# Seven block products for eight in the second dense layer, in tiles of 512 tokens

## The chip, the cores and the metric

The kernel runs on one core of one Trainium2 chip. The metric is the device time of one execution in microseconds (us). The engines are named as in the profile: PE does the matrix multiplications, PEld its weight loads, ACT is the scalar engine, DVE the vector engine, POOL the general-purpose engine, SP the one that issues most of the transfers. Each engine runs its own list of instructions in order and waits on semaphores for the others.

## What is computed

Three stages follow each other: a gated linear attention over 4 batches, 8 heads, 768 positions and 48 channels, and two dense two-matrix blocks over the 3072 tokens.

```python
state = alpha[t] * state + k[t] v[t]^T        # per batch and head
x     = q[t] . state                          # gathered into 3072 x 384
h = x @ w_in;  g = where(h >= 1, h, where(h <= -1, 0, (h + 1)**2 / 4));  x2  = g @ w_out     # first layer
h = x2 @ w_in2;  g = maximum(0.01 * h, h);                                out = g @ w_out2   # second layer
```

Both layers have `w_in` of 384 x 2048 and `w_out` of 2048 x 384, all in float32. The change is in the second layer.

## The kernel before

Every matrix operand is split into a high and a low part (`fp32r`), and one block product of 128 x 128 weights with 256 tokens is three matrix instructions: high x high, high x low, low x high. The tokens are cut into 12 parts of 256 (`PARTS`), the 2048 inner columns into 8 steps of 256 (`STEPS`), and one counter G runs over 96 steps of the first layer and 96 of the second.

A step on PE is `up(G)` (line 607): 2 blocks of inner columns by 3 blocks of the 384 inputs, 18 matrix instructions into a bank of `hid`; then `down(G - 2)` (line 627): 3 output blocks by 2 inner blocks, 18 instructions that add into `acc`. The two steps of lag (`LAG`) leave the other engines time for the activation. In the first layer that is ACT `v_step` (line 332), DVE `gate_step` (lines 501 and 506), ACT `hi_step` (line 342) and POOL `lo_step` (line 295). In the second it is ACT `v_step` (line 335), DVE `leaky_step` (line 512), ACT `hi_step` and DVE `lo_step` (line 518). The attention's blocks are woven into the steps of the first layer, four steps to a block; its DVE, ACT and POOL work ends with step 87.

The weights of both layers lie split in SBUF for the whole of their layer: `wi_hi`, `wi_lo`, `wo_hi`, `wo_lo`. SP loads them raw in 16 pieces a layer (`raw`, 384 KB each), ACT makes the high part (line 153), POOL or DVE the low part (lines 301 and 524). Pieces of the second layer follow in the last steps of the first, as the old ones fall free. The result of the first layer goes through DRAM (`x2_scratch`) and comes back by part, where ACT (line 371) and DVE (line 494) split it. At the end, the last output part goes out in three pieces, one per output block, each as soon as its sums are complete (lines 423, 426, 590).

The order of the work is written out by hand in each engine's list; nothing reorders it.

## Time and profile before

| quantity | value |
|---|---|
| runs | 896.57, 898.65, 898.99 us (median 898.65) |
| profiled execution | 898.43 us, of which the traced span is 896.6 us |
| PE busy | 98% of the span, 9264 matrix instructions |
| DVE, ACT, POOL busy | 48%, 36%, 25% |
| DMA | 53 MB moved, mean 59 GB/s |

The profile lists busy time by engine, the chain of work that ended last, groups of instructions with the mean time of one, and each instruction in order of time. A busy engine is not by itself the bound: a wait shows as idle time with what ended it.

### The profile page before, as it was taken

The page shows a single profiled execution, that of the slowest core. Times are in us where ns is not written, and L with a number is a line of the kernel's source. Part 1 is how long each engine was busy: PE and PEld are TensorE (multiplying, and loading weights), DVE is VectorE, ACT ScalarE, POOL GpSimd, SP SyncE. Part 2 cuts the span into 40 slices and gives each one's busy share as a digit, 9 for nine tenths or more (in the row PEclk, how much of TensorE's full clock was granted, in tenths as well). Part 3 has the DMA queues.
Part 4 walks back from the last instruction along what each step waited for, and adds up shares of the span by engine and source line. Part 5 has one row for each costly group of instructions (what it writes and reads, how often), then busy time and mean ns, then how long its engine had stood idle before and what let it go on. Part 6 is the DMA issues. An engine that isn't in the chain of part 4 may idle for free.

```text
span 896.6 us, 21338 instructions
## 1 busy us (share of the span) xinstructions
PE 881.1 (98%) x9264; PEld 866.3 (97%) x9264; DVE 430.9 (48%) x637; ACT 319.9 (36%) x505; POOL 221.2 (25%) x167
## 2 busy tenths in 40 slices
PE   5899999999999999999999999999999999999998
PEld 4899999999999999999999999999999999999998
DVE  6985555555555555555437633333333333323332
ACT  3643333333333233332336533333333333333332
POOL 4783343333333333333326600000000000000000
PEclk9999999999999999999999999999999999999999
DMA  7622122121212221222313301101100110110000
GB/s 266 230 83 78 48 69 72 52 84 55 66 48 66 61 66 48 78 66 61 124 37 124 107 1 37 36 1 37 37 21 17 37 36 2 36 37 1 18 19 19
DMA packets 23998, 53.34 MB, mean 59 GB/s; under 512 B 2656, under 2 KB 3040, under 8 KB 23904
## 3 DMA queue, kind: packets, MB, share of 16 engines
q1 hardware_dynamic: 23904, 51.98, 18.1%
q8 instruction: 73, 1.20, 0.5%
q14 instruction: 21, 0.17, 0.1%
HBM read 42.53 MB, written 9.44 MB: 58 GB/s over the span
## 4 chain that ended last, share of the span: by engine, by line
PE 98%; DVE 1%; issue 0%; ACT 0%; DVEq 0%
PE hid L607 45%; PE acc L627 44%; PE att L680 4%; PE att L656 3%; PE att L667 1%; PE att L643 1%; DVE h_t L437 0%; PE acc L656 0%; DVE wi_lo L524 0%; PE acc L643 0%; DVE hid L501 0%; ACT act_v L332 0%; DVE qk_in L456 0%; DVE x_lo L487 0%; ACT x_hi L363 0%
## 5 line engine op out<-in xcount | busy, mean ns | idle before, releaser
L607 PE MATMUL hid<-x_hi,wi_hi 128*128 128x256 f32 x1152 | 323.8, 281 | 4.9 <-DVE wi_lo L524 3.2
L627 PE MATMUL acc<-g_hi,wo_hi 128*128 128x256 f32 x1152 | 319.7, 278 | 0.0
L607 PE MATMUL hid<-x_lo,wi_hi 128*128 128x256 f32 x1152 | 319.2, 277 | 0.0
L607 PE MATMUL hid<-x_hi,wi_lo 128*128 128x256 f32 x1152 | 319.1, 277 | 0.0
L627 PE MATMUL acc<-g_lo,wo_hi 128*128 128x256 f32 x1152 | 318.1, 276 | 0.0
L627 PE MATMUL acc<-g_hi,wo_lo 128*128 128x256 f32 x1152 | 318.0, 276 | 0.0
L607 PEld LDWEIGHTS hid<-x_hi,wi_hi 128*128 128x128 f32 x1152 | 216.9, 188 | 12.3 <-issue 9.7
L607 PEld LDWEIGHTS hid<-x_hi,wi_lo 128*128 128x128 f32 x1152 | 217.2, 189 | 0.0
L607 PEld LDWEIGHTS hid<-x_lo,wi_hi 128*128 128x128 f32 x1152 | 217.0, 188 | 0.0
L627 PEld LDWEIGHTS acc<-g_hi,wo_hi 128*128 128x128 f32 x1152 | 216.3, 188 | 0.2 <-DVE g_lo L518 0.2
L627 PEld LDWEIGHTS acc<-g_lo,wo_hi 128*128 128x128 f32 x1152 | 216.3, 188 | 0.0
L627 PEld LDWEIGHTS acc<-g_hi,wo_lo 128*128 128x128 f32 x1152 | 216.3, 188 | 0.0
L295 POOL TENSOR_TENSOR g_lo<-g_f,g_hi 128x512 fp32r<-128x512 f32 x96 | 137.0, 1427 | 269.7 <-ACT g_hi L342 269.6
L512 DVE TENSOR_TENSOR g_f<-hid,act_v 128x512 f32<-128x512 f32 x96 | 66.4, 691 | 254.8 <-ACT act_v L335 254.8
L342 ACT ACTIVATE g_hi<-g_f 128x512 fp32r<-128x512 f32 x192 | 121.5, 633 | 188.5 <-DVE g_f L506 124.7
L501 DVE TENSOR_TENSOR hid<-hid,act_v 128x512 f32<-128x512 f32 x96 | 67.1, 699 | 166.5 <-ACT act_v L332 166.5
L335 ACT ACTIVATE act_v<-hid 128x512 f32<-128x512 f32 x96 | 57.4, 598 | 188.2 <-PE hid L607 188.2
L332 ACT ACTIVATE act_v<-hid,half_bias 128x512 f32<-128x512 f32 x96 | 66.1, 689 | 154.5 <-PE hid L607 154.5
L506 DVE SCALAR_TENSOR_TENSOR g_f<-act_v,hid 128x512 f32<-128x512 f32 x96 | 66.0, 687 | 3.3
L518 DVE TENSOR_TENSOR g_lo<-g_f,g_hi 128x512 fp32r<-128x512 f32 x96 | 65.4, 681 | 0.1
L301 POOL TENSOR_TENSOR wo_lo<-raw,wo_hi 128x768 fp32r<-128x768 f32 x16 | 31.9, 1995 | 9.4 <-ACT wo_hi L153 9.3
L437 DVE TENSOR_TENSOR_SCAN h_t<-a_in,seed_h 128x516 f32<-128x516 f32 x24 | 33.5, 1395 | 1.5 <-DMA a_in<-alpha_dram 1.4
(68 smaller groups left out, 465.5 us busy)
## 6 DMA issues: line engine op xcount, KB each, us to landing
raw<-w_dram SPq DMA_DIRECT2D x32, 384.0 KB, 4.2
a_in<-alpha_dram SPq DMA_DIRECT2D x24, 258.5 KB, 3.0
qk_in<-k_dram SPq DMA_DIRECT2D x24, 256.0 KB, 2.6
qk_in<-q_dram SPq DMA_DIRECT2D x24, 256.0 KB, 2.7
v_in<-v_dram SPq DMA_DIRECT2D x24, 256.0 KB, 2.9
x_scratch<-o_sb SPq DMA_DIRECT2D x12, 384.0 KB, 3.6
qk_in<-x_scratch SPq DMA_DIRECT2D x12, 384.0 KB, 3.4
out_dram<-o_sb SPq DMA_DIRECT2D x11, 384.0 KB, 2.6
```

What stands on the lines that cost most here:

```text
L295: nc.gpsimd.tensor_tensor(g_lo[:, G % GB, :], g_f[:, G % 2, :], g_hi[:, G % GB, :].bitcast(F32), ALU.subtract).then_inc(g_lo_ready, 1)
L332: nc.scalar.activation(act_v[:, G % 2, :], hid[:, G % 2, :], ACT.Relu, bias=half_bias[:], scale=0.5).then_inc(v_ready, 1)
L335: nc.scalar.activation(act_v[:, G % 2, :], hid[:, G % 2, :], ACT.Copy, scale=0.01).then_inc(v_ready, 1)
L342: nc.scalar.activation(g_hi[:, G % GB, :], g_f[:, G % 2, :], ACT.Copy).then_inc(g_hi_ready, 1)
L437: nc.vector.tensor_tensor_scan(h_t[:, 1:SPAN + 1][:, ::-1], a_in[:, n % 2, 1:SPAN + 1][:, ::-1], seed_h[:, 1:SPAN + 1][:, ::-1], 0.0, ALU. ...
L501: nc.vector.tensor_tensor(hid[:, G % 2, :], hid[:, G % 2, :], act_v[:, G % 2, :], ALU.max).then_inc(t_ready, 1)
L506: nc.vector.scalar_tensor_tensor(g_f[:, G % 2, :], act_v[:, G % 2, :], 1.0, hid[:, G % 2, :], ALU.min, ALU.mult).then_inc(g_ready, 1)
L512: nc.vector.tensor_tensor(g_f[:, G % 2, :], hid[:, G % 2, :], act_v[:, G % 2, :], ALU.max).then_inc(g_ready, 1)
L518: nc.vector.tensor_tensor(g_lo[:, G % GB, :], g_f[:, G % 2, :], g_hi[:, G % GB, :].bitcast(F32), ALU.subtract).then_inc(g_lo_ready, 1)
L607: last = nc.tensor.matmul(hid[:, G % 2, sub * PT:(sub + 1) * PT], wt[:, f, s * P:(s + 1) * P], x[:, part % 2, f, :], start=(f == 0 and n = ...
L627: last = nc.tensor.matmul(acc[:, o, 0:PT], wt[:, 2 * j + sub, o * P:(o + 1) * P], g[:, G % GB, sub * PT:(sub + 1) * PT], start=(j == 0 and ...
L680: return nc.tensor.matmul(bank(n, 0)[part, k * P:(k + 1) * P], lhsT, rhs, start=start, stop=stop, skip_group_check=True)
```

## The change

The second layer handles two parts, 512 tokens, as one tile (`TILES` = 6), and each of its 8 steps of inner columns is a **period** (`PERIODS` = 48). Even and odd tokens are the two column blocks, two of the three 128-row input blocks and two of the inner blocks are the rows, and these 2 x 2 blocks are multiplied by Strassen's scheme in Winograd's form with seven products; the third input block (in `down`, the third output block) is multiplied plainly, four products. A product is still three matrix instructions over 256 tokens. So a period has 11 products up and 11 down, where two old steps had 12 and 12.

The scheme needs sums:

- of weights: four sums of 128 x 128 blocks per piece, so nine blocks where six were. They are formed under steps 10 to 74 of the first layer, one piece in four steps: SP loads a raw piece, DVE forms the sums (`sum_step`, four instructions of 128 x 128), ACT the high parts (`comb_hi_step`, 128 x 128 and two of 128 x 512), POOL the low parts (`comb_lo_step`, the same shapes), and SP stores all to DRAM (`mixed_weights`, 1152 KB a piece). `split_hi` and `split_lo` of the second layer's weights are gone from the end of the first.
- of x2: five sums per tile (`x_sum_step`), and ten blocks to split where six were (`x_mixed_step`, `x_mixed_lo_step`), in steps 2 to 6 of the tile before.
- of the activation: four sums in each period (`g_sum_step`), and eight blocks to split (`gb_hi`, `gt_hi`, `gb_lo`, `gt_lo`).
- of partial results: three copies out of PSUM by ACT and three additions by DVE in each period give h11, h22, h12; h21 is complete in PSUM. The activation is now one ACT instruction with the function Lrelu on each block. At each tile's end DVE combines seven totals in eight instructions (`final_step`) and ACT copies two.

The old weights leave no room for nine blocks of all pieces, so POOL's queue brings `wo` back once (`load_wo`, eight transfers) and `wi` in every period, two periods ahead, into three slots (`load_wi`). `down` for period p runs as five filling pieces (`fill`) between the products of period p + 2.

```diff
+            def load_wi(p):
+                if p < 2:
+                    pool.wait_ge(comb_stored, 16 * PIECES)
+                elif p == 2:
+                    pool.wait_ge(down_done, LAYER)
+                else:
+                    pool.wait_ge(y_full, p - STREAM + 1)
+                nc.gpsimd.dma_start(wi_piece(p), wc_dram[WI, p % STEPS]).then_inc(wi_loaded[p % STREAM], 16)
...
+            def load_wo(j):
+                pool.wait_ge(comb_stored, 16 * PIECES)
+                pool.wait_ge(hidden_ready if j < 4 else down_done, LAYER - STEPS + (2, 3, 5, 6)[j % 4])
+                nc.gpsimd.dma_start(wo_piece(j), wc_dram[WO, j]).then_inc(wo_loaded[j], 16)
...
+                if G in (80, 81):
+                    load_wi(G - 80)
+                if G - LAYER + STEPS in (2, 3, 5, 6):
+                    load_wo((2, 3, 5, 6).index(G - LAYER + STEPS))
+            load_wo(4)
+            load_wi(2)
+            load_wo(5)
+            for p in range(PERIODS):
+                if p + STREAM < PERIODS:
+                    load_wi(p + STREAM)
+                if p in (0, 1):
+                    load_wo(6 + p)
...
+            def leaky(ready, out_ap, in_ap):
+                nc.scalar.activation(out_ap, in_ap, ACT.Lrelu, alpha=0.01).then_inc(ready, 1)
+            def g12_step(p):
+                act.wait_ge(h12_ready, p + 1)
+                leaky(g12_ready, g_in[:, p % 2, GB12], g_in[:, p % 2, GB12])
...
+            def period(p):
+                u, j = divmod(p, STEPS)
+                if p:
+                    g12_step(p - 1)
+                act.wait_ge(p1_done, p + 1)
+                if p:
+                    act.wait_ge(h11_ready, p)
+                nc.scalar.activation(partial[:, 0], acc_x, ACT.Copy).then_inc(p1_copied, 1)
+                if p:
+                    gb_hi_step(p - 1)
+                act.wait_ge(u2_done, p + 1)
+                if p:
+                    act.wait_ge(h12_ready, p)
+                nc.scalar.activation(partial[:, 1], acc_x, ACT.Copy).then_inc(u2_copied, 1)
+                act.wait_ge(h11_ready, p + 1)
+                leaky(g11_ready, g_in[:, p % 2, GB11], g_in[:, p % 2, GB11])
+                if p:
+                    gt_hi_step(p - 1)
+                act.wait_ge(u3_done, p + 1)
+                if p:
+                    act.wait_ge(h22_ready, p)
+                nc.scalar.activation(partial[:, 2], acc_x, ACT.Copy).then_inc(u3_copied, 1)
+                act.wait_ge(h22_ready, p + 1)
+                leaky(g22_ready, g_in[:, p % 2, GB22], g_in[:, p % 2, GB22])
+                act.wait_ge(c21_done, p + 1)
+                if p >= 2:
+                    act.wait_ge(gb_lo_ready, p - 1)
+                leaky(g21_ready, g_in[:, p % 2, GB21], acc_x)
+                if p == 0:
+                    out_step(PARTS - 1)
+                if j in (3, 4, 5) and u + 1 < TILES:
+                    x_mixed_step(u + 1, j - 3)
+                if j == 1 and u:
+                    final_step(u - 1)
...
+            def g_sum_step(p):
+                b = g_in[:, p % 2]
+                dve.wait_ge(g11_ready, p + 1)
+                dve.wait_ge(g22_ready, p + 1)
+                dve.wait_ge(g12_ready, p + 1)
+                if p:
+                    dve.wait_ge(gt_hi_ready, p)
+                nc.vector.tensor_tensor(g_mix[:, 0:2], b[:, GB12:GB22 + 1], b[:, GB11:GB12 + 1],
+                                        ALU.subtract).then_inc(g_summed, 1)
+                dve.wait_ge(g_summed, 3 * p + 1)
+                nc.vector.tensor_tensor(g_mix[:, 2], b[:, GB22], g_mix[:, 0], ALU.subtract).then_inc(g_summed, 1)
+                dve.wait_ge(g_summed, 3 * p + 2)
+                dve.wait_ge(g21_ready, p + 1)
+                nc.vector.tensor_tensor(g_mix[:, 3], b[:, GB21], g_mix[:, 2], ALU.subtract).then_inc(g_summed, 1)
...
+                    nc.vector.tensor_copy(final[:, 2], total(Q1)).then_inc(final_added, 1)
+                    dve.wait_ge(final_added, 8 * u + 1)
+                    nc.vector.tensor_tensor(o2[:, 0], total(Q2), final[:, 2], ALU.add).then_inc(final_added, 1)
+                    nc.vector.tensor_tensor(final[:, 0], total(Q6), final[:, 2], ALU.add).then_inc(final_added, 1)
+                    dve.wait_ge(final_added, 8 * u + 3)
+                    nc.vector.tensor_tensor(final[:, 1], total(Q7), final[:, 0], ALU.add).then_inc(final_added, 1)
...
+            def period(p):
+                u, j = divmod(p, STEPS)
+                if p:
+                    g_sum_step(p - 1)
+                dve.wait_ge(z_done, p + 1)
+                dve.wait_ge(p1_copied, p + 1)
+                nc.vector.tensor_tensor(g_in[:, p % 2, GB11], acc_z, partial[:, 0], ALU.add).then_inc(h11_ready, 1)
+                if p:
+                    gb_lo_step(p - 1)
+                    gt_lo_step(p - 1, 0)
+                dve.wait_ge(u3_copied, p + 1)
+                dve.wait_ge(p5_done, p + 1)
+                nc.vector.tensor_tensor(g_in[:, p % 2, GB22], acc_y, partial[:, 2], ALU.add).then_inc(h22_ready, 1)
+                if p:
+                    gt_lo_step(p - 1, 1)
+                if j in (2, 3) and u + 1 < TILES:
+                    x_sum_step(u + 1, j - 2)
+                if j in (4, 5, 6) and u + 1 < TILES:
+                    x_mixed_lo_step(u + 1, j - 4)
+                if j == 1 and u:
+                    final_step(u - 1, 0)
+                    final_step(u - 1, 1)
+                dve.wait_ge(y_full, p + 1)
+                dve.wait_ge(u2_copied, p + 1)
+                nc.vector.tensor_tensor(g_in[:, p % 2, GB12], acc_y, partial[:, 1], ALU.add).then_inc(h12_ready, 1)
...
+            def product(to, weights, wu, moving, mu, first, last):
+                (w_hi, w_lo), (m_hi, m_lo) = weights, moving
+                for n, (wt, x) in enumerate(((w_hi, m_hi), (w_hi, m_lo), (w_lo, m_hi))):
+                    done = nc.tensor.matmul(to, wt[:, wu], x[:, mu], start=first and n == 0, stop=last and n == 2,
+                                            skip_group_check=True)
+                return done
...
+                    product(total(Q1), weights, V11, moving, GB11, first, last)
+                elif part == 1:
+                    product(total(Q2), weights, V12, moving, GB21, False, last)
+                    product(total(Q6), weights, S2, moving, GT2, first, last)
+                    done = product(total(Q7), weights, S3, moving, GT3, False, last)
+                    if last:
+                        done.then_inc(totals_ready, 1)
...
+                product(acc_x, weights, A11, moving, XB11, True, False).then_inc(p1_done, 1)
+                fill(0)
+                if p:
+                    pe.wait_ge(h11_ready, p)
+                product(acc_z, weights, A12, moving, XB21, True, False)
+                product(acc_z, weights, A13, moving, XB31, False, True).then_inc(z_done, 1)
+                if p:
+                    pe.wait_ge(h12_ready, p)
+                product(acc_y, weights, S1, moving, XT1, True, False).then_inc(p5_done, 1)
+                pe.wait_ge(p1_copied, p + 1)
+                product(acc_x, weights, S2, moving, XT2, False, False).then_inc(u2_done, 1)
+                fill(1)
+                pe.wait_ge(u2_copied, p + 1)
+                product(acc_x, weights, S3, moving, XT3, False, False)
+                product(acc_x, weights, A23, moving, XB32, False, False).then_inc(u3_done, 1)
+                fill(2)
+                pe.wait_ge(u3_copied, p + 1)
+                product(acc_x, weights, A22, moving, XT4, False, False)
+                product(acc_x, weights, A23, moving, XD3, False, True).then_inc(c21_done, 1)
+                fill(3)
+                pe.wait_ge(h22_ready, p + 1)
+                product(acc_y, weights, S4, moving, XB22, False, False)
+                product(acc_y, weights, A13, moving, XB32, False, True).then_inc(y_full, 1)
+                fill(4)
...
-            for G in range(2 * LAYER - LAG, 2 * LAYER):
-                down(G)
+            down(LAYER - LAG)
+            for p in range(PERIODS):
+                period(p)
+            for p in range(PERIODS - 2, PERIODS):
+                for part in range(5):
+                    mixed_down(p, part)
```

The matrix list in the middle of a step of the second layer, on PE. Before, one wait stands between 18 instructions and the next 18 (`hid` and `acc` are the two sums):

```order
L607 MATMUL hid<-x_hi,wi_hi 128x256
L607 MATMUL hid<-x_lo,wi_hi 128x256
L607 MATMUL hid<-x_hi,wi_lo 128x256
L627 MATMUL acc<-g_hi,wo_hi 128x256 [waits g_lo_ready]
L627 MATMUL acc<-g_lo,wo_hi 128x256
L627 MATMUL acc<-g_hi,wo_lo 128x256
```

Now, from the second product into `acc_x` to the third and the fourth of the same period (`att` holds the three partial sums, `xm_all` the x2 blocks, `gm_all` the activation, `wi_c` and `wo_a` the weights, `acc` and `hid` the totals):

```order
L951 MATMUL att<-xm_all,wi_c 128x256 [waits p1_copied]
L951 MATMUL att<-xm_all,wi_c 128x256 x2
L951 MATMUL acc<-gm_all,wo_a 128x256 x9
L951 MATMUL att<-xm_all,wi_c 128x256 [waits u2_copied]
L951 MATMUL att<-xm_all,wi_c 128x256 x5
L951 MATMUL acc<-gm_all,wo_a 128x256 x6
L951 MATMUL hid<-gm_all,wo_a 128x256 x3
L951 MATMUL att<-xm_all,wi_c 128x256 [waits u3_copied]
L951 MATMUL att<-xm_all,wi_c 128x256 x5
```

Three waits for ACT's copies of the running sum now lie within the period, with nine filling instructions ahead of the second and of the third.

DVE's list in the second layer, before, where a part of x2 is split between two steps:

```order
L512 TENSOR_TENSOR g_f<-hid,act_v 128x512 [waits g_lo_ready,v_ready]
L518 TENSOR_TENSOR g_lo<-g_f,g_hi 128x512 [waits down_done,g_hi_ready]
L494 TENSOR_TENSOR x_lo<-qk_in,x_hi 128x768 [waits x_hi_ready]
L512 TENSOR_TENSOR g_f<-hid,act_v 128x512 [waits g_lo_ready,v_ready]
L518 TENSOR_TENSOR g_lo<-g_f,g_hi 128x512 [waits down_done,g_hi_ready]
```

Now, in the second period of a tile, from h22 over the totals of the tile before to h12 and the next period's first sum (`o` is the output, `g_in_all` the block activations):

```order
L821 TENSOR_TENSOR g_in_all<-att,partial 128x256 [waits p5_done,u3_copied]
L782 TENSOR_TENSOR gm_all<-g_in_all,gm_all 128x512 [waits gt_hi_ready]
L794 COPY final<-acc 128x256 [waits x2_stored_1,x2_stored_0,totals_ready]
L796 TENSOR_TENSOR o<-acc,final 128x256 [waits final_added]
L797 TENSOR_TENSOR final<-acc,final 128x256
L799 TENSOR_TENSOR final<-acc,final 128x256 [waits final_added]
L802 TENSOR_TENSOR final<-acc,final 128x256 [waits totals_ready]
L804 TENSOR_TENSOR o<-acc,final 128x256 [waits final_added]
L805 TENSOR_TENSOR o<-acc,final 128x256
L807 TENSOR_TENSOR o<-hid,final 128x256 [waits final_added]
L833 TENSOR_TENSOR g_in_all<-att,partial 128x256 [waits u2_copied,y_full]
L766 TENSOR_TENSOR g_in_all<-g_in_all 128x512 [waits g12_ready,gt_hi_ready,g22_ready,g11_ready]
```

The eight instructions of the totals stand ahead of h12, on which the next period's sums, and PE, wait.

## Rows read from the trace of the kernel before

**Rows 1.** The page's busy time by engine, with share and instruction count:
```profile
PE 881.1 (98%) x9264; PEld 866.3 (97%) x9264; DVE 430.9 (48%) x637; ACT 319.9 (36%) x505; POOL 221.2 (25%) x167
```

**Rows 2.** The page's chain that ended last, by engine:
```profile
PE 98%; DVE 1%; issue 0%; ACT 0%; DVEq 0%
```

**Rows 3.** Windows: stretch, length, busy us (instructions) by engine, PEclk, DMA share, GB/s:
```profile
core 0: us, PE busy (x) PEld busy (x) DVE busy (x) ACT busy (x) POOL busy (x), PEclk, DMA share, GB/s
504.80:894.10 389.30, 389.22 (x3433) 388.85 (x3431) 133.15 (x203) 136.06 (x216) 4.42 (x2) 1.00 0.07 24
...
480.00:500.00 20.00, 20.00 (x179) 20.00 (x179) 18.09 (x16) 14.26 (x21) 17.70 (x10) 1.00 0.52 174
```

**Rows 4.** Timeline of the second layer: start us, us, engine, line, operation [idle before]:
```profile
501.92 0.28 PE L607 MATMUL hid<-x_hi,wi_hi 128*128 128x256 f32 x1
...
506.00 0.28 PE L607 MATMUL hid<-x_hi,wi_hi 128*128 128x256 f32 x1
...
703.77 0.28 PE L607 MATMUL hid<-x_hi,wi_lo 128*128 128x256 f32 x1
...
704.08 0.60 ACT L335 ACTIVATE act_v<-hid 128x512 f32<-128x512 f32 x1 [1.23 <-PE hid L607]
...
704.71 0.69 DVE L512 TENSOR_TENSOR g_f<-hid,act_v 128x512 f32<-128x512 f32 x1 [2.79 <-ACT act_v L335]
...
705.32 0.68 DVE L518 TENSOR_TENSOR g_lo<-g_f,g_hi 128x512 fp32r<-128x512 f32 x1
```

**Rows 5.** Timeline of the first layer, ACT and then POOL:
```profile
307.77 0.69 ACT L332 ACTIVATE act_v<-hid,half_bias 128x512 f32<-128x512 f32 x1 [1.28 <-PE hid L607]
308.35 0.59 ACT L348 ACTIVATE k_n<-att 128x512 f32<-128x512 f32 x1
...
306.57 1.29 POOL L295 TENSOR_TENSOR g_lo<-g_f,g_hi 128x512 fp32r<-128x512 f32 x1 [5.12 <-ACT g_hi L342]
```

**Rows 6.** Timeline of the start:
```profile
0.80 1.28 ACT L384 ACT_TABLE_LOAD   x1 [0.80 <-PEq L764]
...
18.79 0.53 DVE L487 TENSOR_TENSOR x_lo<-acc,x_hi 128x384 fp32r<-128x384 f32 x1
...
19.46 0.36 PE L607 MATMUL hid<-x_hi,wi_hi 128*128 128x256 f32 x1 [1.69 <-DVE x_lo L487]
```

**Rows 7.** Groups by line: shapes, count, busy us, mean ns of one, idle before:
```profile
L342 ACT ACTIVATE g_hi<-g_f 128x512 fp32r<-128x512 f32 x192 | 121.5, 633 | 188.5 <-DVE g_f L506 124.7 <-DVE g_f L512 63.5
L512 DVE TENSOR_TENSOR g_f<-hid,act_v 128x512 f32<-128x512 f32 x96 | 66.4, 691 | 254.8 <-ACT act_v L335 254.8
L332 ACT ACTIVATE act_v<-hid,half_bias 128x512 f32<-128x512 f32 x96 | 66.1, 689 | 154.5 <-PE hid L607 154.5
L518 DVE TENSOR_TENSOR g_lo<-g_f,g_hi 128x512 fp32r<-128x512 f32 x96 | 65.4, 681 | 0.1
L335 ACT ACTIVATE act_v<-hid 128x512 f32<-128x512 f32 x96 | 57.4, 598 | 188.2 <-PE hid L607 188.2
...
L371 ACT ACTIVATE x_hi<-qk_in 128x768 fp32r<-128x768 f32 x12 | 10.0, 837 | 0.0
...
L423 ACT ACTIVATE o_sb<-acc 128x256 f32<-128x256 f32 x1 | 0.4, 383 | 3.1 <-PE acc L627 3.1
```

**Rows 8.** Instructions on tile x_lo: duration min/median/max ns, first and last start us:
```profile
L494 DVE TENSOR_TENSOR x_lo<-qk_in,x_hi x12: 951/952/2051, 483.8 to 840.6; 128x768 fp32r<-128x768 f32 x12
```

**Rows 9.** DMA issues: count, KB each, median us to landing:
```profile
raw<-w_dram SPq DMA_DIRECT2D x32, 384.0 KB, 4.2
...
out_dram<-o_sb SPq DMA_DIRECT2D x11, 384.0 KB, 2.6
out_dram<-o_sb SPq DMA_DIRECT2D x3, 128.0 KB, 1.7
```

**Rows 10.** Timeline of the end:
```profile
893.74 0.28 PE L627 MATMUL acc<-g_hi,wo_lo 128*128 128x256 f32 x1
...
894.46 0.33 SPq L259 DMA_DIRECT2D out_dram<-o_sb  x1
```

More of the change, by code:

```diff
@@ new lines, in weight_part @@
+        def weight_part(hi, kind, j):
+            return cols(w1, (kind * STEPS + j) * 2 * PW + (0 if hi else PW), PW)
+        raw = cols(raw_all, 0, RAWS, PW)
+        at = 0
+        a_in, at = cols(att_all, at, 2, SPAN + 1), at + 2 * (SPAN + 1)
+        qk_in, at = cols(att_all, at, 4 * TOK), at + 4 * TOK
+        v_in, at = cols(att_all, at, 2, H * HEADW), at + 2 * H * HEADW
+        h_t, at = cols(att_all, at, SPAN + 1), at + SPAN + 1
+        g_t, at = cols(att_all, at, SPAN), at + SPAN
@@ L394, in _ @@
             split_hi(act, 2)
-            for G in range(2 * LAYER):
+            for G in range(LAYER):
                 part, j = divmod(G, STEPS)
@@ L611, in up, with down_rows, down_wait @@
                 last.then_inc(hidden_ready, 1)
-            def down(G):
+            def down_rows(G, o):
+                part, j = divmod(G, STEPS)
+                hi = weight_part(True, WO, j).rearrange("p (k m) -> p k m", k=2)
+                lo = weight_part(False, WO, j).rearrange("p (k m) -> p k m", k=2)
+                for sub in range(2):
+                    for n, (wt, g) in enumerate(((hi, g_hi), (hi, g_lo), (lo, g_hi))):
+                        last = nc.tensor.matmul(acc[:, o, 0:PT], wt[:, sub, o * P:(o + 1) * P],
+                                                g[:, G % GB, sub * PT:(sub + 1) * PT],
+                                                start=(j == 0 and sub == 0 and n == 0),
+                                                stop=(j == STEPS - 1 and sub == 1 and n == 2),
+                                                skip_group_check=True)
+                if o == KD - 1:
+                    last.then_inc(down_done, 1)
+            def down_wait(G):
                 part, j = divmod(G, STEPS)
@@ L714, in _ @@
             mix(1)
-            for G in range(2 * LAYER):
+            for G in range(LAYER):
                 n = G // 4 + 2
@@ L728, in _ @@
                     down(G - LAG)
[L729 to L730 removed]
+            down(LAYER - LAG)
+            for p in range(PERIODS):
+                period(p)
+            for p in range(PERIODS - 2, PERIODS):
+                for part in range(5):
+                    mixed_down(p, part)
 def kernel(q, k, v, alpha, moe_w_in, moe_w_out, moe2_w_in, moe2_w_out):
```

548 lines of the change are left out of this document (371 added, 177 removed).

## The prediction

> **What bounds the kernel now.** I read the busy times first: PE is busy for 98% of the span, DVE for 48% [rows 1]. A busy PE can still be waiting in small pieces, so the chain that ended last comes next; it too is 98% PE [rows 2]. The windows then show that this holds in the second layer by itself: PE 389.22 of 389.30 us at the full granted clock (PEclk 1.00, the 2.4 GHz level), with DVE at a third, POOL nearly idle and DMA at 7% [rows 3]. The timeline gives the price of a matrix instruction there: two first instructions of a step stand at 501.92 and 506.00, 4.08 us apart with 36 instructions between, so **0.1133 us** each, waits included [rows 4]. So in the second layer only fewer instructions shorten the time, and whatever makes PE wait lengthens it.
>
> **Prices of the hand-offs.** The last matrix instruction of a group starts at 703.77 and ACT starts on its result at 704.08; ACT ends at 704.68 and DVE starts at 704.71 [rows 4]. So a PE result is usable 0.31 us after its last instruction's start, which is 0.17 after the next one's place in the list plus 0.03 hand-off; between ACT and DVE it costs 0.03 to 0.04. PE restarts 0.14 us after the end of what it waited for (19.32 to 19.46 [rows 6]). An instruction that need not wait starts before its predecessor ends: on ACT 308.35 against 308.46, 0.11 early [rows 5], on DVE 705.32 against 705.40, 0.08 early [rows 4].
>
> **What is removed.** 72 matrix instructions for 512 tokens and 256 inner columns become 66. 48 periods x 6 = 288 instructions x 0.1133 = **-32.6 us**. Of the 9264 on the page, 8976 remain.
>
> **What a period asks of ACT and DVE.** PE needs 66 x 0.1133 = 7.48 us. ACT: a copy out of PSUM of 256 columns 0.38 [rows 7]. A high part of 1024 columns is not in the trace; 512 take 0.633 and 768 take 0.837 [rows 7], so 1.04 by the same slope. Lrelu is not in the trace either. Its nearest rows at 512 columns are a copy, 0.598 from PSUM and 0.633 from SBUF, and a Relu with a bias tile, 0.689 [rows 7]; scaled to 256 columns that is 0.42 to 0.51 from SBUF. The changed instruction names no bias tile, so I take 0.42. Four Lrelu, three copies and two of 1.04 are 4.9 us. DVE: 512 columns 0.69 or 0.68 [rows 7], 768 0.95 [rows 8], so 0.27 per 256: 0.42 for 256 and 1.22 for 1024. A period has three of 512, five of 256, one of 1024: 5.4 us. Both fit into 7.48, but the order inside must fit too.
>
> **A steady period, walked through** (0 = first instruction of P1, the first product). PE's places: P1, one fill, two products into z, one into y, then U2 at 1.70 to 2.04, fill, U3 3.06 to 3.74, fill, C21 from 4.76, fill, y again 6.12 to 6.80, fill, 7.48. y is readable at -0.51 (of the period before). DVE h12 -0.47 to -0.05; ACT g12 -0.01 to 0.41; DVE's three sums 0.45 to 2.05, the later two each waiting for the one before; h11 1.97 to 2.39. ACT meanwhile copies P1 (readable 0.51) 0.55 to 0.93, where PE asks for it at 1.70; high parts 0.82 to 1.86; copy of U2 2.25 to 2.63, asked for at 3.06; g11 2.52 to 2.94; high parts of the sums 2.83 to 3.87; copy of U3 3.95 to 4.33, asked for at 4.76, or 4.62 with the restart. The tightest place has **0.29 us** left, so no steady period waits. The DVE part (h12, three sums, h11) may grow by some 0.5 us in all, 0.1 us an instruction, before PE feels it; g22, g21 and the low parts come later in the period and have over 0.5 us.
>
> **Where it does wait.** (a) Tile turns, five times: the totals put eight instructions, 8 x 0.42 less overlaps = 3.0 us, ahead of h12 on DVE. h12 then ends at 1.35 of the next period where PE wants to start y at 1.36: 0.1. Behind it g12 and then the copy of P1 end at 2.1 instead of 0.93: PE waits 0.4 at U2. The sums run to 3.4, h11 to 3.8, ACT's chain to 5.5: 0.35 at C21. 0.85 x 5 = **+4.2**. (b) Start: periods 0 and 1 have no fill from `down` of this layer. In period 1 PE has 24 instructions, 2.7 us, from P1 to C21, while h12, g12, three sums, h11, g11, high part, copy take 4.9 with hand-offs; with 0.4 in periods 0 and 2 that is **+2.9**. In there is the new table load ahead of the first Lrelu, 1.28 as at the start [rows 6], which mostly lies in ACT's idle time. (c) Before the last `down`, DVE's low parts come about 5.0 us after the last y, against 33 + 6 instructions on PE: **+0.8**. Sum +7.9.
>
> **The first layer.** Once in four steps (20.4 us) DVE gains four sums of 128 columns (about 0.29 each by the slope above), ACT 1.4 us, POOL 3.2 us (two at 1.29 or more, one small). POOL's low part has 5.12 us of idle time before it in just that step [rows 5], and `down` comes two steps after `up`. Work that DVE, ACT and POOL did for the second layer's weights at the end (18.1, 14.3 and 17.7 of 20 us busy at 480 to 500 [rows 3]) goes away. I take 0, and up to +3 if the stores of sums hold ACT up (ACT waits for the store before the next high part).
>
> **Loads.** A load is 1152 KB = 1.18 MB, three times the largest one here. While busy, the transfers move 174 / 0.52 = 335 GB/s [rows 3]: 3.5 us. One transfer's slope is 256 KB in 0.9 us [rows 9], so 2.6 + 2.7 = 5.3 to landing. Spread as slowly as the raw pieces land, 4.2 us per 384 KB [rows 9], it would be 12.6. One is wanted per 7.48 us. I take the 335, because these are row-wise transfers on the same 16 engines, and 4.1 with x2 and stores among them. At the start seven loads stand in a row from 5.9 us on, and the one for period 5 is wanted at 35.4: 5.9 + 0.5 + 7 x 4.1 + 1.5 = 36.6, late by 1.2. I take **+1.5**; at 5.3 each it would be about +10, at 3.5 nothing.
>
> The Trainium skill, page DMA: Bandwidth & Descriptors, section Anatomy of one DMA, fits a POOL-issued transfer with 2.0 us plus bytes over 436 GB/s. By that estimate a load takes 4.7 us with 2.7 of them on the engines, and the +1.5 would be 0. The same page, section SWDGE vs HWDGE vs iDMA, states that a transfer into float32r always casts and can only be issued by POOL, and gives no rate for casting. No run here shows such a transfer.
>
> **The end.** Before, the last matrix instruction starts at 893.74 and the span ends at 896.6, 2.9 us later, with a 128 KB store [rows 10]. Now ACT copies two blocks (0.03 + 0.65) and 768 KB go out, 2.6 + 1.35 = 3.95 by the slope [rows 9]. With 0.3 for PE's drain and 0.4 for issue and semaphore it is 5.3: **+2.4**.
>
> **Sum.** 896.6 - 32.6 + 7.9 + 0 + 1.5 + 2.4 = 875.8 span. The profiled execution took 1.8 more than its span (898.43, and 0.2 under the median 898.65): **877.6 us**.
>
> **Rivals.**
>
> Loads at less than one per 7.48 us (slower). The weights of `wi` come in every period, and from 158 GB/s down PE runs at the loads' pace. At the raw pieces' pace of 12.6 us the layer gains 48 x 5.1 = 246 us: about 1120. For it: no POOL-issued transfer of any kind is in this trace. Against: 335 GB/s while busy, and three slots that allow 15 us of latency. 0.10.
>
> DVE held up by POOL (slower). POOL's issuing of a load is the one thing it does in the second layer. An L494 took 2.05 us while POOL worked, and 0.95 in the eleven cases where it was idle [rows 8]: 1.1 us lost at once. If each load costs DVE that much among h12, the sums and h11, the 0.5 of slack is used and 0.6 x 48 = 29 us come on top: about 906. It decides from 0.5 us a period, and equals no gain at about 0.9. Against: POOL computes nothing there. 0.13.
>
> The Trainium skill, page SBUF — State Buffer, section Who interferes with whom, says that a DVE instruction with two SBUF inputs is blocked for its whole length by a POOL instruction that reads SBUF, and infers that writing transfer descriptors is no such read. The 2.05 against 0.95 agrees with the first half; by the second this rival falls away.
>
> Lrelu and the 1024-column copies longer than scaled: with 0.51 for each Lrelu and 0.05 more on the copies the margin of 0.29 goes at C21, and the turns grow: +3 to +8, 880 to 886. This lies within the forecast's own range.
>
> The shorter list not shorter: if each group behind a wait cost PE its restart even when the wait is long satisfied, seven waits x 0.14 x 48 = 47 us eat the gain: 925. Against: steps before have two waits per 36 instructions inside the 4.08 and show none. 0.04.
>
> **How the numbers follow.** The forecast as worked out, 877.6, has 0.73: from 871 (no late load, waits some 5 less) to 892 (late loads +10, longer Lrelu). The range reaches on into the second rival, whose price runs from nothing to 906; up to 898 it leaves out the loads, the seven waits and half of that rival: 0.2. A measurement of this kernel can tell about 0.3% from no change: faster below 896, slower above 901. Faster: 0.73 and 0.04 of the DVE rival; same 0.04; the rest, 0.19, slower.
>
> **What would show it.** Right: 8976 matrix instructions, still near 0.113 us apart, periods of 7.5 us with PE idle only at the tile turns (about 0.85 us each, ended by ACT's copies of partial sums), in periods 0 to 2 and at the end; POOL's loads landing in about 5 us; DVE and ACT near 70% busy in the second layer. Wrong: PE idle before each period's first product, ended by a DMA (loads); DVE instructions on two SBUF operands longer than 0.69 for 512 columns (port); idle before C21 in every period (ACT's chain); or idle PE in steps 10 to 74 of the first layer.

## The result: slower by 1.2%, and the profile after

| | before | changed kernel |
|---|---|---|
| median of 4 runs, us | 898.82 | 909.69 |
| span of the profiled execution, us | 896.6 | 905.4 |
| matrix instructions | 9264 | 8976 |

The ratio is 1.012, with a 95% interval of 1.0096 to 1.0143. The forecast was 877.6, with a range of 871 to 898. The profiled execution of the changed kernel took 907.27 us and was the fastest of the four; the other three, at 909.66 to 909.76, left no profile, so what they took longer is not explained here.

The busy times and the chain on the changed kernel's page, which answer to [rows 1, 2]:

```profile
PE 884.9 (98%) x8976; PEld 868.2 (96%) x8976; DVE 607.9 (67%) x1016; ACT 430.0 (47%) x783; POOL 290.9 (32%) x263
PE 90%; DVE 5%; ACT 3%; issue 1%; DVEq 0%; ACTq 0%
```

The 288 instructions are gone, and PE is still busy for 98%. So the time was not lost in waits. What PE waited for says the same (engine and line waited for; us in total, times, longest):

```profile
PE att L951 <- ACT partial L578: 1.6, 2, 1.3
PE acc L951 <- DVE gm_all L782: 0.7, 1, 0.7
PE att L951 <- ACT partial L570: 0.6, 1, 0.6
```

These are all the waits it names from the second layer: 2.9 us, where the forecast has 7.9, with the tile turns' share in pieces too small for this view. The timeline of PE shows where the time is. The first products of two following periods, 66 instructions apart (start us, us, engine, line, operation, count):

```profile
536.70 0.52 PE L951 MATMUL att<-xm_all,wi_ab 128*128 128x256 f32 x3
...
544.55 0.52 PE L951 MATMUL att<-xm_all,wi_ab 128*128 128x256 f32 x3
```

A period takes 7.85 us and not 7.48: **0.1189 us** an instruction instead of 0.1133, with no wait between. The first layer, which the change leaves alone, has the same. From the chains of both kernels, first the changed one, then the one before: the step of `up` that opens every fourth step (start, us, line, count):

```profile
97.13 2.33 PE hid L911 x18
118.25 2.33 PE hid L911 x18
```

```profile
97.26 2.25 PE hid L607 x18
117.67 2.25 PE hid L607 x18
```

Four steps with their share of the attention take 21.12 us after and 20.41 before. The granted clock is 1.00 in both, so it is not the clock (windows of the changed kernel; columns as in [rows 3]):

```profile
60.00:400.00 340.00, 340.00 (x4053) 330.70 (x4052) 218.00 (x352) 126.62 (x218) 176.71 (x144) 1.00 0.39 131
515.00:540.00 25.00, 22.80 (x174) 22.18 (x173) 14.73 (x28) 15.71 (x32) 3.71 (x7) 0.93 0.90 340
```

Apart from a stretch near 30 us, which the kernel before has too, only the start of the second layer shows the lower level, 1.2 GHz, behind PE's waits of 0.60 and 1.28 there: the mean of 0.93 over 25 us costs 7% of them, about 1.7.

What the forecast feared from the other engines did not come. The durations of operations that were scaled from other shapes, and the loads (line, engine, operation, minimum/median/maximum ns; then KB and median us from issue to landing):

```profile
L766 DVE TENSOR_TENSOR g_in_all<-g_in_all x48: 691/692/694, 522.2 to 892.6; 128x512 f32<-128x512 f32 x48
L542 ACT ACTIVATE gm_all<-g_in_all x48: 1048/1052/1061, 522.2 to 892.5; 128x1024 fp32r<-128x1024 f32 x48
L529 ACT ACTIVATE g_in_all<-g_in_all x144: 408/418/421, 518.0 to 892.0; 128x256 f32<-128x256 f32 x144
```

```profile
wi_ab<-mixed_weights POOLq DMA_DIRECT2D x32, 1152.0 KB, 5.6
```

Lrelu takes 0.42 (forecast 0.42), a high part of 1024 columns 1.05 (1.04), DVE's sum on two SBUF operands 0.69 in all 48 periods, and the median load lands in 5.6 us (5.3), well within a period.

So the one thing that changed against the forecast is the pace of matrix instructions in a row. Two theories: it comes from the work beside PE (transfers rose from 62 to 131 GB/s in the first layer), or from where the operands lie in SBUF. The tiles lie one behind the other in the order in which they are declared, and the change declares them anew. In the kernel before, `x_hi` begins 163,008 bytes of a partition behind `wi_hi`, which is 636 x 256 + 192, and the activations of `down` likewise. In the changed kernel the distance from weights to activations is 640 x 256 + 128 in the first layer (`w1` to `x1_all`, `g1_all`), 72 x 256 + 0 in the second layer's `up` (`wi_ab` to `xm_all`) and 656 x 256 + 128 in its `down` (`wo_a` to `gm_all`). Call these distances 192, 128, 0 and 128.

### The profile page after: what moved, and what is told of

The parts are those of the page before. It is cut to its first block, busy times and chain, and to the rows that moved or that the text cites. A ratio compares the mean times of both kernels' runs of the same rounds, so it can differ in the third digit from the quotient of the medians.

```text
span 905.4 us, 21807 instructions
## 1 busy us (share of the span) xinstructions
PE 884.9 (98%) x8976; PEld 868.2 (96%) x8976; DVE 607.9 (67%) x1016; ACT 430.0 (47%) x783; POOL 290.9 (32%) x263
## 4 chain that ended last, share of the span: by engine, by line
PE 90%; DVE 5%; ACT 3%; issue 1%; DVEq 0%; ACTq 0%
PE hid L911 24%; PE acc L923 22%; PE att L951 18%; PE acc L951 9%; PE hid L951 8%; PE att L1080 4%; PE att L1056 3%; PE att L1067 1%; ACT gm_all L546 1%; PE att L1043 1%; ACT g_in_all L529 1%; DVE g_in_all L766 1%; DVE att_all L643 0%; DVE gm_all L782 0%; DVE g_in_all L769 0%
## 5 line engine op out<-in xcount | busy, mean ns | idle before, releaser
L911 PE MATMUL hid<-x_all,w 128*128 128x256 f32 x1728 | 226.8, 285 | 4.8 <-DVE w L710 3.1
L911 PEld LDWEIGHTS hid<-x_all,w 128*128 128x128 f32 x1728 | 212.5, 189 | 12.2 <-issue 9.4
L401 POOL TENSOR_TENSOR g_all<-act_all,g_all 128x512 fp32r<-128x512 f32 x96 | 146.6, 1527 | 236.5 <-ACT g_all L474 235.4
L923 PE MATMUL acc<-g_all,w 128*128 128x256 f32 x1728 | 222.2, 282 | 0.0
L923 PEld LDWEIGHTS acc<-g_all,w 128*128 128x128 f32 x1728 | 212.1, 188 | 0.0
L700 DVE TENSOR_TENSOR hid<-hid,act_all 128x512 f32<-128x512 f32 x96 | 67.1, 699 | 168.7 <-ACT act_all L467 168.7
L951 PE MATMUL att<-xm_all,wi_ab 128*128 128x256 f32 x1056 | 153.3, 284 | 2.5 <-ACT partial L578 1.6
L951 PEld LDWEIGHTS att<-xm_all,wi_ab 128*128 128x128 f32 x1056 | 137.6, 191 | 4.2 <-ACT partial L578 3.1
L951 PE MATMUL att<-xm_all,wi_c 128*128 128x256 f32 x528 | 76.2, 283 | 0.1
L951 PEld LDWEIGHTS att<-xm_all,wi_c 128*128 128x128 f32 x528 | 68.7, 190 | 0.3 <-ACT partial L578 0.3
L766 DVE TENSOR_TENSOR g_in_all<-g_in_all 128x512 f32<-128x512 f32 x48 | 33.2, 692 | 31.5 <-ACT g_in_all L529 31.5
```

The lines of the kernel that those rows point to most:

```text
L401: nc.gpsimd.tensor_tensor(g_lo[:, G % GB, :], g_f[:, G % 2, :], g_hi[:, G % GB, :].bitcast(F32), ALU.subtract).then_inc(g_lo_ready, 1)
L700: nc.vector.tensor_tensor(hid[:, G % 2, :], hid[:, G % 2, :], act_v[:, G % 2, :], ALU.max).then_inc(t_ready, 1)
L766: nc.vector.tensor_tensor(g_mix[:, 0:2], b[:, GB12:GB22 + 1], b[:, GB11:GB12 + 1], ALU.subtract).then_inc(g_summed, 1)
L911: last = nc.tensor.matmul(hid[:, G % 2, sub * PT:(sub + 1) * PT], wt[:, f, sub * P:(sub + 1) * P], x[:, part % 2, f, :], start=(f == 0 and ...
L923: last = nc.tensor.matmul(acc[:, o, 0:PT], wt[:, sub, o * P:(o + 1) * P], g[:, G % GB, sub * PT:(sub + 1) * PT], start=(j == 0 and sub == ...
L951: done = nc.tensor.matmul(to, wt[:, wu], x[:, mu], start=first and n == 0, stop=last and n == 2, skip_group_check=True)
```

## The experiments

**Moving the tiles of the changed kernel.** Unused bytes ahead of the weights and of the activations, nothing else. The first run has both edits, a_w0_m0 only the first, a_w64_m0 only the second:

```diff
+        sb("pad_w", [P, 16])
         x_mix = cols(sb("x_mix", [P, 5 * UNIT]), 0, 5, UNIT)
...
+            sb1("pad_m1", 16)
             att_all = sb1("att_all", ATT_COLS)
...
+        sb2("pad_m2", 16)
         xm_all = sb2("xm_all", 40 * UNIT, F32R)
```

> The changed kernel, with 64 unused bytes a partition ahead of all tiles of weights and 64 more ahead of the tiles of activations: weights then begin at multiples of 128 bytes and activations 64 beyond one, as in the kernel before; in the changed kernel both begin 64 beyond one. Nothing else differs. Theory A (the 0.1189 us between matrix instructions, 0.1133 before, comes from where weights and activations lie in SBUF): 0.1133 in both layers, periods 7.48 us, steps of the first layer 20.41 per four; 34 us less, some 3 of them given back at tile turns and at the start of the second layer: about 875 us. Theory B (it comes from the changed kernel's work beside PE: transfers, POOL, DVE and ACT): unchanged, 909.7.

> The changed kernel with 64 unused bytes ahead of all tiles: weights and activations both begin at multiples of 128 bytes. Theory A1 (weights must begin at a multiple of 128): 0.1133 us between matrix instructions, about 875 us. Theory A2 (weights and activations must not lie in the same half of 128 bytes): still 0.1189, about 909. Theory B: 909.7.

> The changed kernel with 64 unused bytes ahead of the activations alone: weights 64 beyond a multiple of 128, activations at one. Theory A1: 0.1189 us, about 909. Theory A2: 0.1133 us, about 875. Theory B: 909.7.

Measured: 891.09 us (ratio to before 0.9921, interval 0.9906 to 0.9935), 907.57 (1.0103) and 890.67 (0.9914). Two kernels that differ from the changed one by unused bytes alone are 19 us faster, with the same transfers and the same work on every engine: theory B falls. So does A1, since a_w64_m0 leaves the weights where they were and is as fast. A2 got all three signs right, but only half the size. Why, the timeline of a_w0_m64 shows, in the middle of a period: nine instructions of `down` into `acc`, then six of `up` into `att`, then the next:

```profile
589.12 1.19 PE L954 MATMUL acc<-gm_all,wo_a 128*128 128x256 f32 x9
590.15 0.87 PE L954 MATMUL att<-xm_all,wi_c 128*128 128x256 f32 x6
590.86 0.85 PE L954 MATMUL acc<-gm_all,wo_a 128*128 128x256 f32 x6
```

Nine in 1.03 us (0.114 each) against six in 0.71 (0.118). In this run the distance is 192 in the first layer and in `down`, as before, but 64 in `up`.

**The same positions in the kernel before.** This has no other part of the change. Unused bytes ahead of `wi_hi` (`pad_w`) and behind `raw` (`pad_m`); here 64 and 64 bytes:

```diff
+        sb("pad_w", [P, 16])
         wi_hi = sb("wi_hi", [P, KD, DF], F32R)
...
+        sb("pad_m", [P, 16])
         a_in = sb("a_in", [P, 2, SPAN + 1])
```

> The kernel before, with 64 unused bytes ahead of all tiles and 64 more behind the weights, so that weights and activations both begin 64 beyond a multiple of 128, as in the changed kernel. Theories A1 and A2: 6912 matrix instructions of 256 columns at 0.1189 in place of 0.1133, 38 us more less the few that are slow anyway: about 935 us. Theory B: 898.8, unchanged.

Measured: 942.1 us (1.0488, interval 1.0472 to 1.0504), at a distance of 0. Over 6912 matrix instructions of 256 columns the 43.6 us are 0.0063 each. The kernel before, with not one instruction changed, loses more than the whole change was to bring.

**Which distance.** From here on theory C: the distance modulo 256 sets the pace. The next run gives the changed kernel 192 everywhere, with `pad_w` and `pad_m1` as above and this:

```diff
-        sb2("pad_m2", 16)
+        sb2("pad_m2", 48)
...
-        x2_all = sb2("x2_all", ATT_COLS - 40 * UNIT)
+        x2_all = sb2("x2_all", ATT_COLS - 40 * UNIT - 32)
```

The others are the kernel before with `pad_m` alone, of 32 (distance 64) and 48 (distance 128), and with `pad_w` alone (distance 192 at other positions):

> The changed kernel with the tiles moved by unused bytes so that in both layers and in both products the activations begin 192 bytes beyond the weights, modulo 256, as they do in the kernel before. In the run a_w0_m64 that held for the first layer and the second layer's down products (0.1133 us between instructions a few instructions behind a switch), while its up products had a distance of 64 and stood 0.1177 apart. Theory C (the distance modulo 256 sets the pace: 192 gives 0.1133, 64 gives 0.1177, 0 and 128 give 0.1189): periods of 7.48 us in place of 7.66 to 7.77, 48 x 0.24 = 11 us less than 891.1, 1 to 3 of them taken back by longer waits at tile turns: 878 to 882. Rival D (only equal or unequal halves of 128 count, and the 0.1177 comes from the switches between up and down products, or from the waits): 891, unchanged.

> The kernel before with 128 unused bytes ahead of all tiles behind the weights, so that activations begin 64 bytes beyond the weights modulo 256 in place of 192. Theory C: 0.1177 us between the 6912 matrix instructions of 256 columns, 30 us more: about 928. Rival D (the distance is still odd in units of 64): 898.5, unchanged.

> The kernel before with 192 unused bytes behind the weights: a distance of 128 modulo 256, that of the changed kernel's first layer and down products. Theory C and rival D: 0.1189 us, about 937 (942 was measured with a distance of 0).

> The kernel before with all tiles moved on by 64 bytes: the distance stays 192, the positions change. If the distance alone counts (theories C and D): 898.5, unchanged. If the weights' own position counts: some 38 us more.

Measured: a_d192 882.98 us (0.9833, interval 0.9809 to 0.9858); b_d64 926.82 (1.031), b_d128 933.65 (1.0389), b_w64_m0 898.55 (0.9999, interval 0.999 to 1.0009). All four go the way theory C says, b_d128 3 us short of its figure; rival D falls with b_d64. Two instructions of b_d64's second layer that are 18 apart:

```profile
702.04 0.28 PE L608 MATMUL hid<-x_hi,wi_hi 128*128 128x256 f32 x1
...
704.16 0.28 PE L628 MATMUL acc<-g_hi,wo_hi 128*128 128x256 f32 x1
```

2.12 us, or 0.1178 each, the pace of a_w0_m64's `up` at the same distance. And b_w64_m0 shows that the positions themselves don't matter. In b_d64 and b_d128 all tiles behind `raw` move alike, and from 530 us on no engine but PE touches the weights or `raw`, so no other two tiles in use there have a new distance.

The two runs with a distance of 0 don't agree fully. In b_w64_m64 it is a multiple of 256 but not of 512, and two instructions that are 18 apart stand 2.16 us apart, 0.1200 each:

```profile
699.77 0.28 PE L609 MATMUL hid<-x_hi,wi_hi 128*128 128x256 f32 x1
...
701.93 0.28 PE L629 MATMUL acc<-g_hi,wo_hi 128*128 128x256 f32 x1
```

In the changed kernel's `up` it is a multiple of 512, and the whole period ran at 0.1189. So that the pace repeats every 256 bytes is not shown.

a_d192 was 1 to 5 us above its expectation. The starts of its periods show two paces at one distance, which alternate from one tile turn to the next:

```profile
571.03 0.52 PE L954 MATMUL att<-xm_all,wi_ab 128*128 128x256 f32 x3
...
578.80 0.52 PE L954 MATMUL att<-xm_all,wi_ab 128*128 128x256 f32 x3
...
587.05 0.50 PE L954 MATMUL att<-xm_all,wi_c 128*128 128x256 f32 x3
...
594.53 0.50 PE L954 MATMUL att<-xm_all,wi_ab 128*128 128x256 f32 x3
```

7.77 us ahead of a turn's wait and 7.48 behind it. The wait of PE between them (idle before, and what ended it):

```profile
584.21 0.96 PE L954 MATMUL att<-xm_all,wi_ab 128*128 128x256 f32 x6 [0.19 <-ACT partial L581]
```

**Without the waits at the tile turns.** The totals on DVE cut to 8 columns at four of the five turns:

```diff
             def final_step(u, stage):
+                n = slice(0, UNIT if u in (0, TILES - 1) else 8)
...
-                    nc.vector.tensor_copy(final[:, 2], total(Q1)).then_inc(final_added, 1)
+                    nc.vector.tensor_copy(final[:, 2, n], total(Q1)[:, n]).then_inc(final_added, 1)
```

and so on for the other seven.

> The aligned kernel (a_d192) with the eight totals instructions on DVE cut to 8 of their 256 columns at the second to fifth of the five tile turns, so that these hold up nothing; the totals of those tiles are left out. In a_d192 a turn's period took 0.48 us more than its neighbours where the next tile ran at 7.77 us and 1.14 more where the next ran at 7.48 or the other way round, and three tiles of six ran at 7.77. Theory E (a wait of PE at a turn decides in which of two paces, 0.1133 or 0.1177 us between instructions, PE goes on): without waits the pace that holds after the first turn, 7.48, stays to the end: 16 periods at 0.29 less and four turns at 0.5 to 0.8 less, about 7 us less than a_d192's own profile: 878 by the profiled run, 876 by the fastest. Rival F (the pace belongs to the tile, by where its activations lie): the tiles of 7.77 stay, only the turns go: 2 to 3 us less.

Measured: 878.52 us (0.9783, interval 0.9768 to 0.9797), and every steady period at 7.48. Rival F falls: the periods that ran at 7.77 in a_d192 run at 7.48 here, with their operands in the same places. Theory E isn't shown by it, since the turns still wait. At the first turn, whose totals are whole, PE waits for the same copy and a little longer than in a_d192, and the period behind it takes 7.48 like the one ahead:

```profile
568.97 0.50 PE L955 MATMUL att<-xm_all,wi_ab 128*128 128x256 f32 x3
...
576.45 0.50 PE L955 MATMUL att<-xm_all,wi_ab 128*128 128x256 f32 x3
...
582.13 0.96 PE L955 MATMUL att<-xm_all,wi_ab 128*128 128x256 f32 x6 [0.21 <-ACT partial L581]
...
584.97 0.50 PE L955 MATMUL att<-xm_all,wi_c 128*128 128x256 f32 x3
...
592.45 0.50 PE L955 MATMUL att<-xm_all,wi_ab 128*128 128x256 f32 x3
```

So not every wait changes the pace. And the stretch up to the first turn, in which nothing differs from a_d192, ran at 7.48 here and at 7.77 there, so which pace PE enters at the layer's start is not told by the instructions alone. This stretch gave 2 us that the expectation didn't count (the two profiled spans are 8.6 apart, where about 7 were expected), so that 878 was met is in part luck. Four turns still took 0.39 us more. ACT's timeline at one of them, in the second period's end and the third's begin:

```profile
637.52 0.38 ACT L557 ACTIVATE o<-hid 128x256 f32<-128x256 f32 x1 [1.66 <-PE hid L955]
637.80 0.38 ACT L558 ACTIVATE o<-hid 128x256 f32<-128x256 f32 x1
638.07 0.42 ACT L532 ACTIVATE g_in_all<-g_in_all 128x256 f32<-128x256 f32 x1
```

The two copies stand ahead of g12, which DVE's sums wait for. No run takes them away alone.

**Other distances.** Both pads of the activations 8 elements longer, so that the distance is 224, or 8 shorter (160):

```diff
-            sb1("pad_m1", 16)
+            sb1("pad_m1", 24)
...
-        sb2("pad_m2", 48)
+        sb2("pad_m2", 56)
```

> The aligned kernel with all activations 32 bytes further: 224 beyond the weights modulo 256. Theory C as it stands has no value between 192 (0.1133 or 0.1177) and 0 (0.1189). If the pace goes over smoothly, some 0.116 on the whole, about 890 us. If the slower of the two paces at 192 comes from being near an edge and 224 lies further from it, all periods at 7.48: 876.

> The aligned kernel with all activations 32 bytes less far: 160 beyond the weights modulo 256. If the pace goes over smoothly from 128 (0.1187) to 192, about 890 us; if 160 lies further from the edge, all periods at 7.48: 876.

Measured: 904.56 us (1.0071) and 904.91 (1.0081). Both expectations are missed on the high side: the pace does not go over smoothly, it falls off at once. a_d160 too shows two paces, tiles with periods of 7.74 us and tiles with 7.83. In a_d224 a period:

```profile
607.18 0.52 PE L954 MATMUL att<-xm_all,wi_ab 128*128 128x256 f32 x3
...
615.00 0.52 PE L954 MATMUL att<-xm_all,wi_ab 128*128 128x256 f32 x3
```

7.82 us, 0.1185 an instruction. Of the distances tried (0, 64, 128, 160, 192, 224) only 192 has the pace of 0.1133.

**The version that beats both.** a_d192 with the totals whole, but out of the way at the turns. On ACT one copy of 512 columns for two, moved behind the copy of U3 in the next period; on DVE the second half of the totals cut in two stages:

```diff
-                nc.scalar.activation(o2[:, 4], total(C31), ACT.Copy).then_inc(final_copied, 1)
-                nc.scalar.activation(o2[:, 5], total(C32), ACT.Copy).then_inc(final_copied, 1)
+                nc.scalar.activation(o2[:, 4:6].rearrange("p c t -> p (c t)"), hid[:, 0, :],
+                                     ACT.Copy).then_inc(final_copied, 2)
...
                 nc.scalar.activation(partial[:, 2], acc_x, ACT.Copy).then_inc(u3_copied, 1)
+                if j == 2 and u:
+                    final_step(u - 1)
...
                 nc.vector.tensor_tensor(g_in[:, p % 2, GB11], acc_z, partial[:, 0], ALU.add).then_inc(h11_ready, 1)
+                if j == 2 and u:
+                    final_step(u - 1, 2)
...
                 if j == 1 and u:
                     final_step(u - 1, 0)
-                    final_step(u - 1, 1)
...
                 nc.vector.tensor_tensor(g_in[:, p % 2, GB12], acc_y, partial[:, 1], ALU.add).then_inc(h12_ready, 1)
+                if j == 1 and u:
+                    final_step(u - 1, 1)
```

> The aligned kernel (a_d192) with the whole totals kept, but taken off the path at the tile turns: on DVE four of the eight instructions stay ahead of h12, two go behind it, two behind the next h11; on ACT the two copies become one of 512 columns behind the third copy of the next period. In a_short_totals the turns still took 0.39 us more, with ACT's two copies ahead of g12. If DVE's and ACT's totals are the whole of a turn's wait, no turn waits: 0.4 x 5 = 2 us less than a_short_totals (878.5) where all periods run at 7.48, so about 876.5. Theory E (a wait decides the pace, and without one it stays): all 48 periods at one pace, 7.48 or 7.77, so 876.5 or, at the slower pace, 890; which one is not foretold, 7.48 taken as likelier since the short totals kept it. Rival F (the pace goes with the tile): 883.

Measured: **876.43 us** (0.9753, interval 0.974 to 0.9766). The window over 43 periods with all five turns in it shows PE without a gap, and the starts before and behind the period in which a turn's wait fell stand 7.48 apart:

```profile
540.00:860.00 320.00, 320.00 (x2826) 320.00 (x2825) 250.33 (x461) 211.84 (x404) 21.64 (x41) 1.00 0.50 175
```

```profile
578.60 0.50 PE L959 MATMUL att<-xm_all,wi_ab 128*128 128x256 f32 x3
...
586.08 0.50 PE L959 MATMUL att<-xm_all,wi_c 128*128 128x256 f32 x3
```

With no wait at the turns the pace stayed, as theory E expects; rival F's 883 is missed. That the pace that stayed was 7.48 and not 7.77 had not been foretold, so this part of the hit is luck.

## Why the prediction was wrong

The step that failed is the price in "What is removed": 0.1133 us, read in the second layer of the kernel before, was carried over to the changed kernel as if it belonged to the instruction. It belongs to the instruction with its operands at a distance of 192, and there to the faster of two paces. The same mistake stands in "The first layer", which weighs the other engines' work and takes 0, with PE's own pace as it was. The terms one by one, in us:

| term | forecast | changed kernel | a_turns |
|---|---|---|---|
| 288 instructions less | -32.6 | -32.6 | -32.6 |
| first layer | 0 (to +3) | +14.5 | +4.4 |
| pace in the second layer | 0 | +17.7 | 0 |
| tile turns | +4.2 | +2.3 | 0 |
| start of the second layer | +2.9 | +3.9 | +3.9 |
| ahead of the last `down` | +0.8 | +0.7 | +0.9 |
| late loads at the start | +1.5 | 0 | 0 |
| the end | +2.4 | +1.8 | +1.8 |
| sum | -20.8 | +8.3 | -21.6 |
| span, measured against 896.6 | | +8.8 | -20.6 |

How the measured ones are worked out: the second layer's pace is 3168 x (0.1189 - 0.1133). The first layer was done, as it were, at 501.9 before (at the first row of [rows 4] as much of the second layer lay behind as of the first ahead) and at 514.28 + 18 x 0.1189 = 516.4 after, where 514.28 is the start of the second layer's first product and 18 instructions of the first layer are woven in behind it; in a_turns at 504.23 + 18 x 0.1133 = 506.3. The changed kernel's +14.5 is net: its first step begins at 17.59 in place of 19.46, so the pace costs 16.4. A turn's period took 8.30 in place of 7.85. The start is the waits of 0.31, 0.60 and 1.28 and 1.7 for the clock. The end is the time from the last matrix instruction's end to the span's: 4.4, and 2.6 before. Half a microsecond of the changed kernel's 8.8 and one of a_turns' -20.6 stay without a place.

**What held.** The walk through a steady period: no wait in any of them, at either pace. The tile turns: the places were right, and the price of 0.85 lies between the 0.48 and 1.14 of a_d192. But the forecast names only DVE's totals; with four turns' totals cut, 0.39 a turn stayed in a_short_totals, with ACT's two copies ahead of g12, which the forecast doesn't have. a_turns, which moves both, takes the waits away. The slower pace hid part of them in the changed kernel, probably since a longer period leaves DVE more room (argued, not tested). The start: its waits came to 2.2 of the 2.9, and the fall of the clock behind them was missing (it comes in a_turns too; in a_d192, with nearly the same waits, the granted clock is 1.00 over the first 25 us of the layer). The end, within 0.6. Lrelu, the 1024 columns, the loads and the sums under the first layer, none of which made PE wait.

**The rivals.** "DVE held up by POOL" gave 906 and the result is 909.7, yet it is not what happened: its rows would have been DVE instructions above 0.69, and L766 stays within 691 to 694 ns. A time that fits is no evidence for a mechanism while its rows don't. But the two hardly meet. In a steady period POOL's issue is over 0.29 us before L766 begins; only at the layer's start do they overlap, twice, with 0.69 for L766 both times. An overlap and a steady period (start, us, engine, line):

```profile
522.15 0.69 DVE L766 TENSOR_TENSOR g_in_all<-g_in_all 128x512 f32<-128x512 f32 x1 [0.58 <-ACT g_in_all L529]
522.27 0.56 POOL L422 DMA_DIRECT2D wo_b<-mixed_weights  x1
...
559.99 0.53 POOL L417 DMA_DIRECT2D wi_c<-mixed_weights  x1 [7.32 <-PE att L951]
560.81 0.69 DVE L766 TENSOR_TENSOR g_in_all<-g_in_all 128x512 f32<-128x512 f32 x1 [0.65 <-ACT g_in_all L529]
```

As far as two cases go, the Trainium skill's page SBUF — State Buffer, section Who interferes with whom, is thus in agreement: issuing transfers didn't slow DVE. The loads land in 5.6 us; the page DMA: Bandwidth & Descriptors of the Trainium skill, section Anatomy of one DMA, led to an estimate of 4.7, and the measurement decides. The seven waits of a period cost PE nothing by themselves.

**What I could have read.** The trace of before holds both paces, with the same instructions and the same clock, in the first 80 us. The first step of the first layer:

```profile
19.77 0.28 PE L607 MATMUL hid<-x_hi,wi_lo 128*128 128x256 f32 x1
...
21.54 0.28 PE L607 MATMUL hid<-x_hi,wi_lo 128*128 128x256 f32 x1
```

15 instructions in 1.77 us: 0.118 each, 4% over the 0.1133 on which the sum rests. The steps that begin at 40.50 and 60.48 have 0.118 too, the one at 80.98 has 0.1133. A price with two values in one trace, and no reason for the difference, needed a bound from both sides like the others: 6624 matrix instructions x 0.0047 = +31 us, more than the gain that was forecast.

**What stays open.** The runs show that the distance between weights and activations decides, not by what. That the load of the next weights and the running instruction's reading get in each other's way is a guess; the weight loads of the changed kernel's `up` in the second layer take 191 ns on average where they take 188 before. What puts PE into one of the two paces at a distance of 192 is open as well: a_d192 changes at turns with a wait, its runs spread from 880.97 to 887.03 us, and a_short_totals waits without a change. In the first layer the pace changes with no wait of PE at all, across matrix instructions of the attention. From a_d192's chain (18 instructions at 0.1133, then 18 at 0.1178; PE is not idle from 85 to 460 us):

```profile
90.96 2.04 PE hid L914 x18
93.00 2.04 PE acc L926 x18
...
99.47 2.12 PE acc L926 x18
101.59 2.12 PE hid L914 x18
```

So a wait of PE is neither needed nor enough for a change of pace, and theory E doesn't hold as worded. The first layer of a_turns alternates in the same way: at its fifth step it is level with the kernel before (40.54 against 40.50), and from there the slower steps make its 4.4 us. Distances were tried in steps of 32 bytes at the finest and not all of them, and nothing above 256 was separated but by the 64 in a_w0_m64's `up` and the 320 in b_d64, which agree, and by the two zeros above, which don't.

## What to carry to other kernels

When a change declares tiles anew, the price of a matrix instruction is not carried over: compare, tile by tile, how far the activations lie behind the weights modulo 256 bytes of a partition, and keep the distance that the kernel before had, or try it out with unused bytes. It is a cheap experiment, and on a kernel that PE bounds it was worth 3% to 5% here. And where a whole engine's pace shifts in code that the change doesn't touch, look for what all of that code shares, before the stage that was changed.

## What the runs showed of the hardware

Matrix instructions of 256 columns in float32r, each with its own 128 x 128 weights, stand 0.1133 us apart at best, and 0.118 to 0.120 apart with nothing changed but the distance in SBUF: 898.55 us for the kernel before at 192, 926.82 at 64, 933.65 at 128, 942.1 at 0. At the good distance there are two lasting paces, 0.1133 and 0.1177, and the unpadded kernel before has both of them in its first layer.

The Trainium skill, page TensorE: Matmul & The Clock Gate, section Step-by-step: what each phase is for, says that weights and moving operand have read ports of their own, and that "Loading the next tile's weights doesn't steal SBUF read bandwidth from the running matmul." In these runs the relative place of the two was worth up to 4.9% of the whole kernel; no run here shows which access gives way, so the sentence itself is neither confirmed nor refuted, and for the pace the measurement decides.
